# Padding rows of q, k and decays kept in DRAM, decays as a transfer of their own, and the root's table loaded first

**Profile.** One profiled execution on the slowest core, in us unless ns is written; L12 is line 12 of the kernel. 1 busy time (PEld: TensorE's weight loads), 2 busy tenths in 40 slices (PEclk: granted clock), 3 DMA queues, 4 the chain that ended last, 5 costly groups with the idle time before them and its releaser, 6 DMA issues.

```text
span 1772.0 us, 48253 instructions
## 1 busy us (share of the span) xinstructions
PE 1591.2 (90%) x19824; PEld 1525.8 (86%) x19824; DVE 1284.4 (72%) x2471; ACT 721.8 (41%) x1498; POOL 269.6 (15%) x289
## 2 busy tenths in 40 slices
PE   0334589999999999999999999999999999999999
PEld 0334579989989999999999999989999999999999
DVE  7888887887867877877877877777877877742221
ACT  1344445453434444443444444343444444342222
POOL 3443433330110110110110110110110110100000
PEclk9955699999999999999999999999999999999999
DMA  3676599987775786777776787777776786667866
GB/s 74 206 246 210 180 347 350 333 311 243 221 208 185 209 250 198 214 223 213 224 220 189 208 246 204 211 209 219 219 227 194 210 241 208 180 208 245 253 214 214
DMA packets 171609, 397.21 MB, mean 224 GB/s; under 512 B 30848, under 2 KB 64640, under 8 KB 169088
## 3 DMA queue, kind: packets, MB, share of 16 engines
q1 hardware_dynamic: 171392, 394.12, 72.7%
HBM read 351.58 MB, written 42.47 MB: 222 GB/s over the span
## 4 chain that ended last, share of the span: by engine, by line
PE 82%; DMA 3%; issue 2%; SPq 1%; POOL 0%; DVE 0%; ACT 0%; ACTq 0%; DVEq 0%
PE hps L946 34%; PE ops L960 34%; PE sc L850 9%; PE yps L879 2%; DMA wb<-split 1%; PE sc L918 1%; DMA wa<-split 1%; PE sc L863 1%; PE yps L884 1%; PE yps L895 1%; PE yps L881 1%; PE ops L978 1%; DMA split<-w_split 0%; PE yps L904 0%; POOL w_split L399 0%
## 5 line engine op out<-in xcount | busy, mean ns | idle before, releaser
L960 PE MATMUL ops<-wb,hid 128*128 128x384 f32 x3456 | 671.7, 340 | 8.6 <-issue 4.6
L960 PEld LDWEIGHTS ops<-wb,hid 128*128 128x128 f32 x3456 | 596.3, 188 | 17.7 <-issue 7.7
L946 PE MATMUL hps<-xt,wa 128*128 128x384 f32 x2304 | 450.1, 339 | 10.6 <-DMA wa<-split 6.3
L946 PEld LDWEIGHTS hps<-xt,wa 128*128 128x128 f32 x2304 | 406.5, 190 | 13.3 <-DMA wa<-split 7.1
L816 DVE TENSOR_TENSOR hid<-act_t,hid 128x384 fp32r<-128x384 f32 x384 | 213.9, 557 | 259.6 <-ACT act_t L527 178.1
L850 PEld LDWEIGHTS sc<-qx,K 64*64 64x64 f32 x9984 | 190.7, 146 | 156.6 <-issue 155.4
L527 ACT ACTIVATE hid<-hps 128x384 fp32r<-128x384 f32 x256 | 125.4, 490 | 465.9 <-PE hps L946 465.9
L850 PE MATMUL sc<-qx,K 64*64 64x32 f32 (+1 forms) x9984 | 209.9, 230 | 115.6 <-DVE A L686 60.5
L946 PE MATMUL hps<-x2t,wa 128*128 128x384 f32 x1152 | 218.3, 336 | 11.7 <-issue 11.7
L946 PEld LDWEIGHTS hps<-x2t,wa 128*128 128x128 f32 x1152 | 200.2, 188 | 14.0 <-issue 13.6
L365 POOL TENSOR_TENSOR n_s<-n_s,n_i 128x512 f32<-128x512 f32 x24 | 42.6, 1777 | 783.0 <-DVE n_i L588 783.0
(11 more groups left out here) (88 smaller groups left out, 1447.3 us busy)
## 6 DMA issues: line engine op xcount, KB each, us to landing
wa<-split SPq DMA_DIRECT2D x384, 384.0 KB, 4.1
wb<-split SPq DMA_DIRECT2D x384, 384.0 KB, 3.8
split<-w_split SPq DMA_DIRECT2D x48, 768.0 KB, 6.1
ins<-heads_in SPq DMA_DIRECT2D x48, 384.0 KB, 7.9
w_raw<-w SPq DMA_DIRECT2D x64, 192.0 KB, 5.0
vd<-values SPq DMA_DIRECT2D x24, 192.0 KB, 3.9
v_own<-values SPq DMA_DIRECT2D x48, 96.0 KB, 3.7
out<-acc SPq DMA_DIRECT2D x8, 576.0 KB, 3.5
```

The source lines that it names most:

```text
L946: mm = pe.matmul(hps[:, j % 2, 0:TB], w[:, a, k], x[:, c, k], start=(k + a + c == 0), stop=(k == KT_ - 1 and a == 1))
L960: mm = pe.matmul(ops[:, t, 0:DM], hid[:, j % RH, a, t * C:(t + 1) * C], wb[:, j % RB, c], start=first and a + c == 0, stop=last and a == 1)
```

**Old kernel.**

| | before |
|---|---|
| median of 3 runs | 1774.48 us (1772.52 to 1778.82) |
| profiled execution, its own time / span | 1774.05 us / 1772.0 us |
| mean granted TensorE clock | 0.964 |
| TensorE matmul busy | 1591.2 us (90%) |
| VectorE busy | 1284.4 us (72%) |
| ScalarE busy | 721.8 us (41%) |
| GpSimd busy | 269.6 us (15%) |
| DMA traffic | 397.21 MB, 224 GB/s on average |
| loads of `ins` | 48 issues of 384 KB, 7.9 us to landing (median) |

**Reference program.**

```python
mag = np.sqrt(a_re * a_re + a_im * a_im)
scale = np.minimum(mag, 0.999) / (mag + 1e-06)
a_re_n, a_im_n = (a_re * scale, a_im * scale)
for t in range(S):
    ar, ai = (a_re_n[:, :, t, :, None], a_im_n[:, :, t, :, None])
    new_re = ar * S_re - ai * S_im
    new_im = ar * S_im + ai * S_re
    S_re, S_im = (new_re + k[t] (x) v[t], new_im)
    y[:, :, t] = q[t] . S_re
# x = y as (3072, 384)
out = sum_e p[:, e] * (relu(x @ w1[e]) @ w2[e])          # e = 0..3, 384 -> 1024 -> 384
h = out @ w_in;  result = maximum(0.01 * h, h) @ w_out   # 384 -> 2048 -> 384
```

**Modification.** The host's array of q, k and decays now holds the 32 padding rows too (zeros, 128 rows in all), and the zeroing of `ins` is gone, with the semaphores that the first loads waited for. A chunk is still loaded by two transfers, but they are cut by operand and no longer by head: the decays first, on a semaphore of their own, then q and k. Each has 128 rows of 4 KB (512 KB), where one had 48 rows of 8 KB (384 KB). VectorE waits for q and k at their first use. ScalarE computes one root of a constant before its first squares. VectorE's and GpSimd's other constants are no longer waited for at VectorE's start; that wait moves to the first merge of the scores, and VectorE's memsets stand in another order.

```diff
@@ sync
-                if isinstance(n, int) and n < 2:
-                    sp.wait_ge(gaps[c % 2], 2)
-
                 sp.wait_ge(k_rdy, floor((n - 2) * 8 + 1))
                 sp.wait_ge(qk_prod, floor(n - 1))
-                for par in range(2):
-                    src = heads_in[bass.ds(n, 1), par].rearrange("o d s -> (o d) s")
-                    sp.dma_start(ins[64 * par:64 * par + D, c % 2].rearrange("p a b c -> p (a b c)"), src)\
-                        .then_inc(in_ld[c % 2], 16)
+                src = heads_in[bass.ds(n, 1)].rearrange("o p s -> (o p) s")
+                for pair, landing in ((slice(2, 4), a_ld), (slice(0, 2), in_ld)):
+                    sp.dma_start(ins[:, c % 2, pair].rearrange("p a b c -> p (a b c)"),
+                                 src[:, pair.start * WIDTH:pair.stop * WIDTH]).then_inc(landing[c % 2], 16)
@@ gpsimd
-            for half_ in range(2):
-                pool.memset(ins[96:128, half_].rearrange("p a b c -> p (a b c)"), 0.0).then_inc(gaps[half_], 1)
-                pool.wait_ge(gaps[half_], 2)
@@ scalar
-                    act.wait_ge(in_ld[c % 2], landed(b, c))
+                    act.wait_ge(a_ld[c % 2], landed(b, c))
...
+            act.wait_ge(zeroed, 1)
+            act.activation(root[:], tiny[:], ACT.Sqrt).then_inc(rooted, 1)
             for step in range(1, 5):
                 norm(0, 0, step)
@@ vector
             dve.sem_inc(o_free, 3)
-            for half_ in range(2):
-                dve.memset(ins[32:64, half_].rearrange("p a b c -> p (a b c)"), 0.0).then_inc(gaps[half_], 1)
+            dve.memset(tiny[:], TINY).then_inc(zeroed_v, 1)
+            dve.memset(turn[0][:, :, 1 + WIDTH:2 + WIDTH], 1.0).then_inc(zeroed_v, 1)
+            dve.wait_ge(zeroed_v, 2)
+            dve.memset(p_sum[:], 0.0).then_inc(zeroed, 1)
+            dve.memset(heads[:], 0.0).then_inc(zeroed_v, 1)
             dve.memset(spad[:], 0.0).then_inc(zeroed_v, 1)
             dve.memset(A[:], 0.0).then_inc(zeroed_v, 1)
             dve.memset(qx[:], 0.0).then_inc(zeroed_v, 1)
-            dve.memset(heads[:], 0.0).then_inc(zeroed_v, 1)
-            dve.wait_ge(zeroed_v, 4)
+            dve.wait_ge(zeroed_v, 6)
...
-            dve.wait_ge(zeroed, 1)
-            dve.wait_ge(consts, 17)
+            dve.memset(p_rec[:], 0.0).then_inc(zeroed, 1)
+            dve.wait_ge(zeroed, 2)
...
                 dve.wait_ge(n_vec, n * 11 + 11)
+                dve.wait_ge(in_ld[c % 2], landed(b, c))
                 dve.tensor_tensor(qr[:], q, T[0][:, c % 2], ALU.mult).then_inc(qr_rdy, 1)
...
                 if s == 0:
+                    if n == 0:
+                        dve.wait_ge(consts, CONSTS)
@@ host
-        "heads_in": heads_in.reshape(B * CB, 2, D, 4 * NP * C),
+        "heads_in": np.pad(heads_in, ((0, 0), (0, 0), (0, P // 2 - D)) + ((0, 0),) * 3).reshape(B * CB, P, 4 * WIDTH),
```

More of the change, by code:

```diff
@@ L49 @@
 TINY = 1e-18
+CONSTS = 17
 EPS = 1e-6
@@ L110, in program @@
         tiny = sb("tiny", [P, 1])
+        root = sb("root", [P, 1])
         s_old = sb("s_old", [P, 2, NP, D])
@@ L124, in program @@
         yps = ctx.enter_context(nc.psum_tensor("yps", [P, 512], F32))
-        gaps = [sem("gaps0"), sem("gaps1")]
         zeroed = sem("zeroed")
@@ L134, in program @@
         w_st = [sem("w_st0"), sem("w_st1")]
+        a_ld = [sem("a_ld0"), sem("a_ld1")]
         in_ld = [sem("in_ld0"), sem("in_ld1")]
@@ L141, in program @@
         stored = sem("stored")
+        rooted = sem("rooted")
         n_act = sem("n_act")
@@ L196, in landed @@
         def landed(b, c):
-            return (b * (CB // 2) + c // 2 + 1) * 32
+            return (b * (CB // 2) + c // 2 + 1) * 16
         def half(ap, m, which):
@@ L494, in attend @@
                     act.wait_ge(y_done, n + 1)
-                    act.wait_ge(zeroed, 1)
+                    act.wait_ge(zeroed, 2)
                     for hf in range(2):
@@ L552, in _ @@
             dve.memset(qx[:], 0.0).then_inc(zeroed_v, 1)
-            dve.memset(heads[:], 0.0).then_inc(zeroed_v, 1)
-            dve.wait_ge(zeroed_v, 4)
+            dve.wait_ge(zeroed_v, 6)
             for hf in range(2):
                 dve.memset(heads[64 * hf:64 * hf + 64, hf:hf + 1], 1.0).then_inc(zeroed_v, 1)
-            dve.wait_ge(zeroed_v, 6)
-            dve.memset(tiny[:], TINY).then_inc(zeroed_v, 1)
-            dve.memset(turn[0][:, :, 1 + WIDTH:2 + WIDTH], 1.0).then_inc(zeroed_v, 1)
             dve.wait_ge(zeroed_v, 8)
-            dve.memset(p_sum[:], 0.0).then_inc(zeroed, 1)
-            dve.wait_ge(zeroed, 1)
-            dve.wait_ge(consts, 17)
+            dve.memset(p_rec[:], 0.0).then_inc(zeroed, 1)
+            dve.wait_ge(zeroed, 2)
             def norm(b, c, step):
@@ L827, in _ @@
             pe.sem_inc(tr_done, 3)
-            pe.wait_ge(consts, 17)
-            pe.wait_ge(zeroed, 1)
+            pe.wait_ge(consts, CONSTS)
+            pe.wait_ge(zeroed, 2)
             def scores(n, b, c, s):
```

**Effect.** Change in run time: -0.87%.

The kernel is faster. Seven runs of each gave a median of 1772.52 us before and 1760.25 us after (1756.32 to 1764.81); the medians differ by 12.3 us. The ratio that was measured, which is not the quotient of the medians, is 0.9913 with a 95% interval of 0.9892 to 0.9934: about 15 us (1772.52 x 0.0087), with 12 to 19 us inside the interval. The two profiled executions took 1774.05 and 1756.32 us, and their spans differ by 17.5 us: what follows explains those two, and the ratio says what of it is usual.

What follows compares the result with a forecast made beforehand. The prediction took the un-overlapped chain of the first dozen microseconds as what everything waits for: 4.3 us gained there less 0.5 us for padding, about 3.8 us, giving 1770.5 us, range 1764.5 to 1776.5.

Steps and rivals of the forecast that it cites:

- the 3.8 of its sum: Whole kernel: 4.3 us from the earlier start less 0.5 us for the padding, a gain of about 3.8 us.
- I put the landing near 6.5: Kernel start: first load issued at about 0.9 us, its 512 KB of decays landing near 6.5, a gain of nearly 4 us.
- the table load: Kernel start: the 1.28 us table load ahead of the root leaves the chain, so the root follows without a load.
- That gain should pass through: Behind the start: the 4.3 us gain stays, as first-phase attention follows VectorE's chain (busy 88 of 100 us) and moves earlier.
- Against it stand 256 KB more for each chunk: Chunk loads: free at DMA 0.73 busy; at 0.94 some 0.8 us of queue each, perhaps half a microsecond reaching TensorE.
- Later TensorE is busy 295 of 300 us, and the shift stays: Later part of the kernel: TensorE is nearly always busy, so the earlier start is kept as a shift.
- The 0.29 for a faster kernel: Whole kernel: chance 0.29 of being faster by more than 0.3% (5.3 us), through an earlier landing or smoother MLP start.
- The strongest way to a slower kernel: Weight transfers everywhere: padded bytes hold them up, 24 loads at 0.8 us, 19 us less 4.3, about 1789 us; slower 0.09.

**Why the prediction was wrong.**

The prediction was 1770.5 us, within 0.3% of before (1774.48 less the 3.8 of its sum would be 1770.7), from a start 4.3 us earlier less half a microsecond for the 256 KB of padding that each chunk now loads. The gain was about 15 us, and it has two causes of nearly equal size: the earlier start, and the new form of the loads, beside which TensorE stalls less. The second was forecast as a loss of 0.5 us and measured as a gain of 7.5 us, which is the larger part of the miss. With the new start alone (old loads from the third chunk on) the kernel gained 7.3 us, and with the new form of the loads alone (old start) 7.5 us; the ratios 0.9959 and 0.9958 multiply to 0.9917, and the change measured 0.9913.

- **"I put the landing near 6.5": right mechanism, too small.** The issue came at 0.94 us, as said. The squares began at 5.22 us: 512 KB were used 4.3 us after the issue, less than the 4.8 us that the old load gives in proportion, and I had added to that instead of trusting it. A sum on VectorE that no longer waited for GpSimd's masks brought 0.43 us more, and a VectorE product that no longer ran beside a GpSimd multiplication (1.27 to 0.69 us) 0.57 us; the table load, which the prediction also took off the chain, had been hidden but for 0.05 us. These pieces are read from the rows, and were not run apart. The first score matmuls came 6.17 us earlier, where the prediction had 4.3.
- **"That gain should pass through": right.** 6.2 us at the first chunk were 7.7 us at 475 us of the time before, and the kernel with the start alone measured 7.3 us (6.2 us in its profiled execution).
- **"Against it stand 256 KB more for each chunk": this step failed, in its sign.** I counted the loads by bytes (256 KB more for each chunk) and never by what a packet costs. A packet of 8 KB to one of 48 rows took 0.62 us in the median and a chunk 61 us of engine time; one of 4 KB to one of 128 rows took 0.16 us, and a chunk 46 us, with a third more bytes. Leaving the later loads out gained about 10.8 us (6.9 to 14.6), so the old form had itself been a cost of that order, and the padding paid.
- **"Later TensorE is busy 295 of 300 us, and the shift stays": the reading that hid it.** The 5 us left there held a stall of 2.85 us in which, by the DMA records, TensorE waited for a block of its own instructions, and the 5 us behind it at half the clock stood in the busy time. Three such stalls, each ending 1.3 to 1.6 us after a late 16 KB block, make steps of 4.9, 2.4 and 2.0 us, 9.3 of the 17.5 us between the two profiles. They came back at the same three places with the old loads under the new start (3.40, 1.61 and 1.31 us), and with the new loads under the old start the kernel gained 4.4, 2.4 and 1.9 us there.
- **The 0.29 for a faster kernel, "through an earlier landing or a smoother start of the MLPs"**, had half of the cause: the landing came earlier, but neither reason is the loads' form.
- **The strongest way to a slower kernel**, that padded loads hold up the weights everywhere, did not come: between 400 and 1750 us TensorE's waits for weight pieces (`wb`) fell from 1.3 to 0.5 us. It came with the old, unpadded form when that was moved to a later place of the chunk: 11.3 us of such waits and a kernel 10 us slower.

That the old loads cause the loss is shown by the runs: it is gone, or nearly, with three other forms of the loads and without them. That they do it through the instruction blocks is read from the records in time and order, at the same places in both kernels that have the long stalls; that the blocks belong to TensorE is inferred from their number. Whether the length of a packet or the total engine time holds a block up was not separated: 48 rows of 4 KB (0.27 us, 51 us) and 128 rows of 8 KB (0.31 us, 41 us) gained 8.2 and 7.5 us as well.

**What to carry to other kernels.**

Price a transfer by the time that its packets take in the records, each and in sum, and not by its bytes: here a load with a third more bytes, to all 128 rows, was cheaper than the exact one to 48. On an engine that looks full, list the idle gaps whose releaser is "issue" and look at the granted clock behind them; if a gap stands in the middle of a group of ready matmuls, look at which transfers were running, the instruction queue's among them. And a shift that grows in steps along the kernel is not the shift alone: each step has a place where something else changed.

**What the runs showed of the hardware.**

A program can wait for itself. TensorE's instructions came in 160 blocks of 16 KB, about 1 us each, mostly ahead of need. A block whose transfer began 66 matmuls later than in the run after the change went with a stop of TensorE of 2.85 us in place of 0.38 us, and the granted clock was 0.50 for some 5 us after. The Trainium skill (Runtime: NRT & Kernel Launch, "Instruction fetch mechanics") says that instructions are refilled in blocks of 16 KiB by a DMA queue of the sequencer's own, and that the cost is mostly hidden. The trace agrees on the blocks. Their cost was hidden but for a few places: three behind loads of 48 rows of 8 KB (2.85, 2.16 and 1.72 us), and, in the kernel that issued those loads later in the chunk, two with no such load near (2.05 and 1.15 us).

At the same packet size, a packet of a transfer to 48 rows took nearly twice as long as one of a transfer to 128 rows: 0.62 us for 48 rows and 0.31 us for 128 at 8 KB, 0.27 and 0.16 us at 4 KB.
